# A later root, fewer filler products, and halved weight loads in the set-up of a delta-rule attention kernel

**Profile.** One profiled execution on the slowest core, in us unless ns is written; L12 is line 12 of the kernel. 1 busy time (PEld: TensorE's weight loads), 2 busy tenths in 40 slices (PEclk: granted clock), 3 DMA queues, 4 the chain that ended last, 5 costly groups with the idle time before them and its releaser, 6 DMA issues.

```text
span 1159.8 us, 28066 instructions
## 1 busy us (share of the span) xinstructions
PE 1118.3 (96%) x11054; PEld 1072.3 (92%) x11054; DVE 641.7 (55%) x1552; ACT 471.9 (41%) x1068; POOL 365.1 (31%) x386
## 2 busy tenths in 40 slices
PE   6799999999999999999999999999999999999996
PEld 5687787878999999999999999999999999999995
DVE  7968778753464656565564657523434343434432
ACT  5336666873333333334334344323333333333331
POOL 6888993550002102020202102322323232222233
PEclk9999999999999999999999999999999999999998
DMA  8455666557995111010101012472424243434221
GB/s 173 125 135 123 171 159 147 150 138 269 379 354 170 41 42 42 20 42 20 42 20 42 34 32 89 168 231 85 156 88 156 92 148 103 139 102 137 62 68 53
DMA packets 83015, 137.63 MB, mean 119 GB/s; under 512 B 11082, under 2 KB 70450, under 8 KB 81882
## 3 DMA queue, kind: packets, MB, share of 16 engines
q1 hardware_dynamic: 68906, 88.37, 26.6%
q0 software_dynamic: 12992, 28.75, 7.8%
q10 hardware_dynamic: 1008, 18.97, 4.3%
HBM read 82.35 MB, written 53.77 MB: 117 GB/s over the span
## 4 chain that ended last, share of the span: by engine, by line
PE 75%; DVE 1%; issue 0%; ACT 0%; POOL 0%; ACTq 0%; POOLq 0%
PE ps_x L1493 18%; PE ps_x L1583 18%; PE ps_h L1482 18%; PE ps_h L1561 17%; PE ps_r L1541 2%; PE ps_r L1532 2%; DVE hg L1901 0%; ACT hg L1691 0%; POOL out_dram L1448 0%; DVE w_parts L1864 0%; PE ps_r L1600 0%; DVE x_raw L1894 0%; PE ps_r L1510 0%; ACT yT_d L1709 0%; PE ps_r L1508 0%
## 5 line engine op out<-in xcount | busy, mean ns | idle before, releaser
L1583 PE MATMUL ps_x<-hg,w_parts 128*128 128x400 f32 x1152 | 230.2, 346 | 0.0
L1493 PE MATMUL ps_x<-w_parts,hg 128*128 128x400 f32 x1152 | 229.6, 345 | 0.0
L1482 PE MATMUL ps_h<-xg,w_parts 128*128 128x384 f32 x1152 | 222.3, 338 | 0.0
L1561 PE MATMUL ps_h<-xg,w_parts 128*128 128x400 f32 x1116 | 220.6, 345 | 1.1 <-DVE w_parts L1864 1.1
L1493 PEld LDWEIGHTS ps_x<-w_parts,hg 128*128 128x128 f32 x1152 | 209.6, 188 | 0.0
L1901 DVE SCALAR_TENSOR_TENSOR hg<-ps_h,hg 128x400 fp32r<-128x400 f32 x128 | 73.6, 575 | 243.1 <-ACT hg L1691 240.2
L1482 PEld LDWEIGHTS ps_h<-xg,w_parts 128*128 128x128 f32 x1152 | 204.0, 188 | 2.5 <-DVE elu_parts L1758 2.5
L1561 PEld LDWEIGHTS ps_h<-xg,w_parts 128*128 128x128 f32 x1116 | 202.6, 188 | 4.0 <-issue 3.1
L1583 PEld LDWEIGHTS ps_x<-hg,w_parts 128*128 128x128 f32 x1152 | 206.0, 188 | 0.0
L1428 POOL DMA_INDIRECT xs_scratch<-x,rows_now x48 | 49.6, 1033 | 393.8 <-DVE rows_now L1838 293.8
L1691 ACT ACTIVATE hg<-ps_h 128x400 fp32r<-128x400 f32 x128 | 64.7, 505 | 254.7 <-PE ps_h L1561 252.8
(11 more groups left out here) (179 smaller groups left out, 1325.7 us busy)
## 6 DMA issues: line engine op xcount, KB each, us to landing
xs_scratch<-pads SPq DMA_DIRECT2D x2, 5502.0 KB, 42.7
x_rows<-xs_scratch SPq DMA_DIRECT2D x17, 614.1 KB
kqT<-in_kqT_dram SPq DMA_DIRECT2D x48, 192.0 KB, 4.1
carried<-in_w_dram ACTq DMA_DIRECT2D x3, 3072.0 KB
w_raw<-in_w_dram ACTq DMA_DIRECT2D x3, 3072.0 KB
xs_scratch<-pads SPq DMA_DIRECT2D x6, 1375.5 KB, 17.0
out_dram<-pads SPq DMA_DIRECT2D x1, 4800.0 KB, 30.1
xs_scratch<-pads SPq DMA_DIRECT2D x6, 786.0 KB
```

What stands on the lines that cost most here:

```text
L1482: mm = nc.tensor.matmul(ps_h[f % 2][:, 0:TB], wi[:, 1 - a, k, f * P:(f + 1) * P], xr[:, b, k, :], start=(i == 0), stop=(i == len(passes) - 1))
L1493: mm = nc.tensor.matmul(ps_x[t][:, 0:DG], act_r[:, f % RING, a, t * P:(t + 1) * P], wo[:, b, f, :], start=(f == 0 and i == 0), stop=(f == ...
L1561: mm = nc.tensor.matmul(ps_h[f % 2][:, 0:TR], w1, xg[:, b, k, :], start=(m == 0), stop=(m == len(passes) - 1))
L1583: mm = nc.tensor.matmul(ps_y[k][:, 0:TR], w2r[i][:, a, s, k * P:(k + 1) * P], hg[:, s % RING, b, :], start=(s == 0 and m == 0), stop=(s == ...
```

**Old kernel.**

| | us |
|---|---|
| median of 3 runs | 1160.15 |
| lowest, highest | 1159.55, 1161.24 |
| the profiled execution's own time | 1161.79 |
| its span in the profile | 1159.8 |
| TensorE busy in the span | 1118.3 (96%) |
| VectorE, ScalarE, GpSimd busy | 641.7, 471.9, 365.1 |
| mean granted TensorE clock | 0.997 |

**Reference program.**

```python
for t in range(S):                      # attention, per batch and head
    y[t] = q[t] @ state
    state = state + beta[t] * outer(k_n[t], v[t] - k_n[t] @ state)      # k_n: k divided by its norm
x = y by token, 3072 x 384
x = elu(x @ w_in) @ w_out               # 384 -> 2048 -> 384
logits = x @ w_gate + log1p(exp(x @ w_noise)) * noise
out = sum over the top 2 experts of softmax weight * (relu(x @ w1[e]) @ w2[e])
```

**Modification.** Four things are edited. ScalarE takes the second square root (`root_of(1)`) after the copies of the first two gate chunks instead of ahead of them. TensorE runs four filler products of 256 columns in front of the first gate chunk, into columns of a PSUM bank that nobody reads. Of the six filler products of 192 columns after the last gate chunk three are left, ScalarE copies the gate out of PSUM after its placing of inverses instead of before, and TensorE waits for that copy only where chunk 2's key products write the bank. The first six pieces of the ELU network's weights are each loaded in two halves, one with each chunk of a pair, instead of whole with the first chunk.

```diff
--- before.py
+++ after.py
@@ -60,7 +60,7 @@
 
 
 PREPARED = 8
-KEEP_BUSY = 26
+KEEP_BUSY = 29
 EARLY_BLOCKS = 4
 WIDE_BLOCKS = 8
 GATE_WITH = {7: (0, 1), 8: (2, 3, 4), 9: (5, 6, 7), 10: (8, 9, 10, 11), 11: (12, 13, 14, 15)}
@@ -333,11 +333,13 @@
                     sp.dma_start(xt_dram.rearrange("(p h d) t -> h d p t", h=2, d=DH)[h, :, :, at:at + C], yT[n % 2][heads(h)]
                                  ).then_inc(outputs_stored[n % 2], 16)
 
-            def load_weights(i):
+            def load_weights(i, h=0):
 
                 at, to = W_CUTS[i], piece_of(w_raw, raw_half(i), i)
                 if at < WI_COLS:
-                    given = w_io[:, at:W_CUTS[i + 1]]
+                    half_way = (W_CUTS[i + 1] - at) // 2
+                    at += h * half_way
+                    to, given = to[:, h * half_way:(h + 1) * half_way], w_io[:, at:at + half_way]
                 else:
                     to = to.rearrange("p (f d) -> p f d", d=DG)[:, :, 0:D]
                     at = WI_COLS + (at - WI_COLS) // DG * D
@@ -414,8 +416,11 @@
                             load_k(n + K_DEEP)
                     if n + DEEP < NIT:
                         load_v(n + DEEP)
-                    for i in pieces[n % 2:n % 2 + 1]:
-                        load_weights(i)
+                    if len(pieces) == 1 and pieces[0] < W_EARLY:
+                        load_weights(pieces[0], n % 2)
+                    else:
+                        for i in pieces[n % 2:n % 2 + 1]:
+                            load_weights(i)
                 for i in pieces[2:]:
                     load_weights(i)
                 if m == PAIRS - 2:
@@ -530,9 +535,9 @@
                                 mm = nc.tensor.matmul(blocks_of(i)[rows_of(to), h, ca, 0:BLK], k_u, k_u, start=True, stop=True)
                 mm.then_inc(chunk_done, 1)
 
-            def keep_clock(columns):
-
-                nc.tensor.matmul(psum[:, 0, 0:columns], masks[:, 0, 0], masks[:].rearrange("p g s t -> p (g s t)")[:, 0:columns],
+            def keep_clock(columns, bank=0, at=0):
+
+                nc.tensor.matmul(psum[:, bank, at:at + columns], masks[:, 0, 0], masks[:].rearrange("p g s t -> p (g s t)")[:, 0:columns],
                                  start=True, stop=True)
 
             def turn_output_weights(f):
@@ -556,6 +561,8 @@
                         pe.wait_ge(ident_cleared, 3)
                         pe.wait_ge(wgn_loaded, 16)
                         pe.wait_ge(grams_taken, 8)
+                        for _ in range(4):
+                            keep_clock(256, 7, FT1 * GATES)
                     turn_output_weights(f)
                     if f:
                         gate_columns(f - 1)
@@ -570,6 +577,8 @@
                 elif n < 2:
                     pe.wait_ge(grams_taken, (2 * n + c) * 2)
                 else:
+                    if n == 2 and c == 0:
+                        pe.wait_ge(gate_taken, 1)
 
                     pe.wait_ge(masked, (2 * n + c) * 2)
                 for j in range(QP // 2):
@@ -668,7 +677,6 @@
                 gate_work(i)
             pe.wait_ge(blocks_taken, copies_before(NIT // 2))
             gate_columns(FT1 - 1)
-            pe.wait_ge(gate_taken, 1)
             for j in range(KEEP_BUSY, BLK):
                 pe.wait_ge(row_done[0], j)
                 keep_clock(192)
@@ -791,7 +799,7 @@
                                      ).then_inc(yT_ready, 1)
 
             def round_weights(i):
-                act.wait_ge(w_loaded[i], 16)
+                act.wait_ge(w_loaded[i], 32 if i < W_EARLY else 16)
                 if i == 0:
                     act.wait_ge(from_lanes, NSET)
                     for p in range(2):
@@ -843,17 +851,17 @@
                     root_of(0)
                 if EARLY_BLOCKS <= i < WIDE_BLOCKS:
                     take_products((i - EARLY_BLOCKS) // 2, i % 2)
+                for f in chunks_with(i):
+                    take_turned(f)
                 if i == WIDE_BLOCKS - 1:
                     root_of(1)
-                for f in chunks_with(i):
-                    take_turned(f)
-            take_gate()
             act.wait_ge(cleared, len(by_pool))
             for n in range(2):
                 for r in (0, 2):
                     place(n, r)
             for r in (1, 3):
                 place(0, r)
+            take_gate()
             take_solved(0, 0)
             for m in range(PAIRS + 1):
                 a, b = 2 * m, 2 * m + 1
```

**Estimate beforehand.** Bound by TensorE and ScalarE passing sixteen gate chunks, one every 1.8 us, then seven fillers before the first solve. 2.5 less 0.75 is 1.8 us, passed on by later pairs: 1158.2 us, range 1156.4 to 1160.3.

**Outcome.** About level: a run takes 0.22% less time than it did.

| | before | after |
|---|---|---|
| median of 20 runs, us | 1161.82 | 1158.84 |
| lowest, highest | 1158.42, 1165.12 | 1155.77, 1164.25 |
| profiled execution, span | 1159.8 | 1154.6 |

The ratio of the times is 0.9978, with a 95% interval from 0.9968 to 0.9989: the change takes off 2.6 us, and between 1.3 and 3.7. The profiled execution of after is one of its quicker ones (1156.64 us), so the 5.2 us between the two spans is more than the change is worth.

The account below looks back on a forecast made before the run.

Parts of the forecast that it names:

- the stretch behind the last gate product: Between last gate product and first solve: three fillers fewer and the 0.47 us copy wait moved, together 2.5 us less.
- The early products and the later root: Front of the gate chain: 3.7 us of products replace TensorE's 3.55 us idle; whole chain 0.75 us later.
- The step that failed: Gate chain behind the early products: first copy follows the transposes by 0.9 us as before, at 36.7 instead of 35.92.
- VectorE later, at no cost: VectorE's elimination ends 2.7 us later, at 72.9, still in front of the first solve at about 77.4; costs nothing.
- The rival in which late engines hold up the first pairs: First pairs: VectorE and GpSimd 2.7 us later, or clock falls; 1162.5 us. Chance of slower by over 0.2%: 0.11.
- The halved weight loads "neither gain nor cost": Weight loads: halving spreads traffic over a pair and should neither gain nor cost.

**Why the prediction was right, and where it was not.**

The forecast was 1158.2 us, 1.95 us under the 1160.15 known then (1.8 by its own sum); measured were 1158.84 us, 3.0 under the median of before in the same 20 runs (1161.82), or 2.6 by the ratio of 0.9978 (0.9968 to 0.9989). The term with most weight was right, one was mis-sized, and a probable gain was put at nothing. That the time itself fell 0.6 us from the forecast is in part luck, as the kernel before turned out 1.7 us longer than the figure it started from.

**Main cause: the stretch behind the last gate product became shorter.** With nothing but the edits there (the late edits: three filler products fewer, the gate's copy and its wait moved) the kernel took 0.9979 of the time before (0.9964 to 0.9994), 2.4 us less. Ahead of the first solve, TensorE makes gate columns out of sixteen chunks of weights, which it passes to and fro with ScalarE (the gate chain). In the traces the way from the last of these products to ScalarE's first copy of a solved block was 6.4 and 5.9 us without these edits and 3.6 to 4.0 us with them, in six kernels. The prediction's 2.5 us for it was right: the fillers left took 3.12 us in place of 5.06, where 3.0 was forecast, and the wait of 0.47 us went. In the trace of the full change the solve's first copy also came 0.3 us sooner after its start, as the clock rose at 76.22, ahead of the first solve, and not at 80.32, behind its start. That is not the fillers' doing alone: with nothing but the halved loads, and all seven fillers, it rose at 78.60, ahead of the first solve too. The first solve, forecast at 77.4 us, started at 76.26.

**The early products and the later root: right that they nearly cancel, mis-sized by some 0.5 us.** The prediction had the gate chain end 0.75 us later, with 3.7 us of products in front of it. Measured, the products took 3.50 us, and products and chain together 41.1, 41.1 and 41.9 us in three kernels with the products, against 40.9, 41.0 and 41.6 in three without them and with the early root: 0.2 us more on average, less than the spread. The step that failed is the rate: it took every duration behind the products as before. They brought TensorE from 1.2 to 2.4 GHz (granted clock 1.00): three transposes took 0.52 us instead of 0.87, and the second copy came 1.19 us after the first, not 1.53. But TensorE then ran ahead of its own instructions and waited 2.14 us for them, and its clock was at 1.2 GHz again (granted 0.50) from 42 us on. So the clock gave back only some 0.5 us of the 0.75.

What the sum hid is that the two edits are a gain and a cost of some 3 us each: products and chain took 40.9 to 41.6 us with neither, 38.0 with the later root alone, 41.1 with both. Without the early products, and with the rest as changed, the first copy of a solved block came at 74.56 us instead of 76.84, and the time was 0.9952 of before (0.9933 to 0.9971), 5.6 us less. With whole weight loads the products made a similar difference: 0.9996 with them (0.9979 to 1.0013), 0.9962 without (0.9948 to 0.9976). With the products in place, putting the root back to its early place changed nothing that could be measured (0.9979, 0.9967 to 0.9992).

**VectorE later, at no cost: right.** The elimination was forecast 2.7 us later and was 1.8 (its last turns began at 68.32 us, before at 66.50). It did not end where the prediction read it, at 70.2 before: one more transpose followed, which ended at 72.64 before and 74.47 after, still 1.8 us ahead of the first solve. VectorE then idled 3.66 us ahead of its first residual. GpSimd was 1.75 us later too with its elimination (the step of 128x510 at 71.41 instead of 69.66 us), and took its first work of the pairs at 82.42 instead of 82.52. The rival in which late engines hold up the first pairs, or the clock falls there, did not come about: the clock rose at 76.22 us and stayed up through the pairs.

**The halved weight loads "neither gain nor cost": probably wrong.** In three comparisons they lowered the time by 0.0018, 0.0012 and 0.0010 of the kernel before, 2.1, 1.4 and 1.2 us; no one of them stands clear of its interval. The pairs were 187.2, 187.2, 187.8 and 188.2 us with whole loads and 184.4, 184.7, 185.3 and 186.0 with halved ones, and TensorE's waits for its instructions (up to 250 us) 2.9 to 3.9 us against 0.9 to 1.7. The prediction looked at which data waited for the loads, and not at the instructions, which come by DMA as well: the page has a queue of kind instruction with 79 packets and 1.29 MB, each a block of 16384 bytes, and 52 of 53 such waits in the eight traces end 1.2 to 1.6 us after one of them has landed. The Trainium skill, "Runtime: NRT & Kernel Launch", section "Instruction fetch mechanics", says that each sequencer refills its instructions in 16 KiB blocks over a DMA queue of its own and that this is mostly hidden. The size agrees (16384 bytes each); hidden it was not, with 3.5 us of issue waits in the pairs before.

That large loads hold up the instruction blocks is argued, not shown. The blocks did not take longer on their way: from 76 to 190 us they took 1.15 to 1.18 us on average in the four kernels with whole loads, and 1.13 to 1.26 in the four with halved ones. So if the loads matter, it is by when a block sets out, which no run here isolates. And a part of the difference is chance. Up to the output copy of chunk 12, behind which no load is halved, the pairs took 105.6 to 109.3 us with whole loads and 104.4 to 106.4 with halved ones, which overlap. Of the 2.5 us between the means, 1.1 arose behind that point.

**The size.** 2.4 us behind the gate and about 1.5 from the halved loads would be some 4 us, with the root and the products at zero; the measured 2.6 (1.3 to 3.7) is less. The kernel with the root, the products and the late edits, but whole loads, gained only 0.5 us (0.9996, 0.9979 to 1.0013), where the late edits alone gave 2.4. So root and products together may cost some of it, but the intervals overlap, and this stays open. One thing points there: 6 of the full change's 20 executions had a mean granted clock of 0.996 or 0.997, so without the recorded dip of the others (0.98), and took 1160.79 us on average, against 1158.35 of the other 14. Against the average of before (1161.56) that is 0.8 and 3.2 us. The early products may have failed to raise the clock in the six; no trace of that kind was kept, so this is not shown.

**What to carry to other kernels.**

When an engine's idle time is filled to keep its clock up, price the filler as work on the path: four products of 3.5 us in all, in a gap of 3.55 us, cost nothing only as long as no other edit closed the gap, and then they cost all that it gave. Take the engine's rate from the durations of like instructions, not from the clock column, and ask which level a forecast's durations belong to. In a stretch with one engine after the other, look at the waits marked issue too: instructions come by DMA beside the data.

**What was not expected of the hardware.**

- The clock column read 1.00 for the first 80 us of the kernel before, while three transposes took 0.88 us, as long as under a recorded 0.50 in the kernel after. The trace's first clock entry is at 80.32 us: a column of full clock at the start of a trace may be an absent record.
- A short stretch at 2.4 GHz can be lost at once: after 3.5 us of products TensorE went through two chunks at the higher rate, then waited 2.14 us for instructions (2.69 and 2.15 us in two other kernels with the same products), and fell to 1.2 GHz, at which it stayed until the fillers just ahead of the first solve.
- The late fillers bring the clock up with seven products (5.06 us) or four (3.12 us): the products behind the first solve took 0.54 and 0.53 us. When it rises varies: with seven the clock's entry came 6.1 and 4.6 us after the first filler's start in two kernels, and with four 3.0 to 3.9 us after it in six.
- TensorE goes on 1.2 to 1.6 us after a block of 16384 bytes of its instructions has landed (52 of 53 waits). Such a wait can be long: up to 2.36 us in the pairs and 2.69 us right after the clock had risen.
